# Dividing and transposing an attention batch's weights one step later

**Trace summary.** How to read it: one execution, slowest core, us unless ns; L and a number is a source line. 1 busy time by engine, 2 the same in 40 slices (tenths; PEclk the granted TensorE clock), 3 DMA queues, 4 the chain that set the end, 5 groups by cost and what they waited for, 6 DMA issues and landing times.

```text
span 1571.1 us, 29186 instructions
## 1 busy us (share of the span) xinstructions
PE 1537.3 (98%) x10808; PEld 1357.8 (86%) x10808; DVE 761.3 (48%) x1418; ACT 647.3 (41%) x1362; POOL 614.4 (39%) x629
## 2 busy tenths in 40 slices
PE   6979999999999999999999999999999999999999
PEld 3548889898989889898999989898988898989898
DVE  4774545445454544446444534444534544544343
ACT  4665444444454544444433323333323333323232
POOL 1336434434343434434454434433433433432222
PEclk9989999999999999999999999999999999999999
DMA  9982212212121212112336456547456546544642
GB/s 378 401 311 68 97 54 77 73 56 90 37 96 30 84 53 82 67 63 102 129 136 261 156 231 221 210 163 286 166 202 246 204 169 261 193 195 177 232 182 106
DMA packets 63082, 249.24 MB, mean 159 GB/s; under 512 B 5392, under 2 KB 22800, under 8 KB 46864
## 3 DMA queue, kind: packets, MB, share of 16 engines
q1 hardware_dynamic: 62992, 248.01, 41.9%
HBM read 200.28 MB, written 47.71 MB: 158 GB/s over the span
## 4 chain that ended last, share of the span: by engine, by line
PE 92%; DVE 4%; ACT 2%; issue 1%; DMA 1%; POOL 0%; SPq 0%; DVEq 0%; ACTq 0%
PE ps L1548 25%; PE ps L1526 22%; PE ps L1163 19%; PE ps L1176 18%; PE ps L220 3%; PE ps L129 1%; DVE max L686 1%; PE ps L834 1%; PE ps L845 1%; PE ps L801 0%; DVE sum L724 0%; DVE a L716 0%; PE ps L154 0%; DVE max L713 0%; PE ps L775 0%
## 5 line engine op out<-in xcount | busy, mean ns | idle before, releaser
L1548 PE MATMUL ps<-w_down,h_part 128*128 128x512 f32 x1728 | 428.7, 393 | 0.0
L1365 POOL TENSOR_TENSOR h_part<-c,h_part 128x384 fp32r<-128x384 f32 x192 | 210.2, 1099 | 470.1 <-ACT h_part L1394 470.1
L1526 PE MATMUL ps<-x,w_up 128*128 128x384 f32 x2016 | 383.2, 336 | 0.3 <-issue 0.2
L1548 PEld LDWEIGHTS ps<-w_down,h_part 128*128 128x128 f32 x1728 | 321.5, 188 | 58.3
L1526 PEld LDWEIGHTS ps<-x,w_up 128*128 128x128 f32 x2016 | 357.4, 188 | 16.6 <-issue 1.0
L1163 PEld LDWEIGHTS ps<-h_part,w_rest 128*128 128x128 f32 x2304 | 313.3, 188 | 54.8 <-issue 50.0
L1163 PE MATMUL ps<-h_part,w_rest 128*128 128x288 f32 x2304 | 346.4, 299 | 1.5 <-DVE y_out L1119 1.4
L1176 PE MATMUL ps<-a_part,m_part 128*128 128x288 f32 x2304 | 337.9, 295 | 5.7 <-DVE hid L1127 3.7
L1176 PEld LDWEIGHTS ps<-a_part,m_part 128*128 128x128 f32 x2304 | 315.4, 188 | 10.2 <-DVE hid L1127 5.0
L1046 POOL TENSOR_TENSOR h_part<-hid,h_part 128x288 fp32r<-128x288 f32 x192 | 160.5, 836 | 359.9 <-ACT h_part L1084 359.9
L1127 DVE TENSOR_TENSOR hid<-hid,ps 128x288 f32<-128x288 f32 x192 | 86.4, 450 | 283.0 <-ACT hid L1082 283.0
(11 more groups left out here) (93 smaller groups left out, 955.9 us busy)
## 6 DMA issues: line engine op xcount, KB each, us to landing
w_up<-w2d SPq DMA_DIRECT2D x48, 1792.0 KB, 7.2
w_down<-w2d SPq DMA_DIRECT2D x48, 1024.0 KB, 7.4
w2d<-ring SPq DMA_DIRECT2D x56, 256.0 KB, 2.0
k<-kT SPq DMA_DIRECT2D x8, 1152.0 KB, 11.5
q<-qT SPq DMA_DIRECT2D x8, 1152.0 KB, 11.7
yT<-y_out SPq DMA_DIRECT2D x16, 576.0 KB, 3.0
x_raw<-yT SPq DMA_DIRECT2D x6, 1536.0 KB, 10.4
v<-v SPq DMA_DIRECT2D x8, 1024.0 KB, 12.2
```

Source lines behind the costliest of these rows:

```text
L1365: nc.gpsimd.tensor_tensor(part[:, 1, :], c[:, k, :], part[:, 0, :].bitcast(F32), ALU.subtract).then_inc(h_lo, 1)
L1526: last = nc.tensor.matmul(bank(pair, j), W.tile(pair, j, w, k), xin.x[turn][:, j, x, k, :], start=(k == 0 and q == 0), stop=(k == 1 and q ...
L1548: last = nc.tensor.matmul(ps[:, t, :], h_part[:, pair % 2, k, h, at:at + P], W.down[:, pair % 2, f, w * BANK:w * BANK + BANK], start=(pair ...
```

**Old kernel.**

| what | before |
|---|---|
| time, median of 3 runs | 1571.08 us (1570.69 to 1573.1) |
| the profiled execution's own time | 1572.93 us |
| its span in the profile | 1571.1 us |
| TensorE busy | 1537.3 us (98%) |
| VectorE, ScalarE, GpSimd busy | 761.3, 647.3, 614.4 us |
| mean granted clock of TensorE | 0.992 |
| transfers in the first three 1/40 slices of the span | 378, 401, 311 GB/s |

**Task.**

```python
def sm_attn(qq, kk, vv):
    s = scale * np.matmul(qq, kk.transpose(0, 1, 3, 2))
    s = s - np.max(s, axis=-1, keepdims=True)
    a = np.exp(s)
    a = a / (np.sum(a, axis=-1, keepdims=True) + 1e-09)
    return np.matmul(a, vv)
p_packed = sm_attn(p, k, v)                # q, k, v (8, 8, 576, 64), p (8, 8, 32, 64)
out = sm_attn(q, p_packed, p_packed)
...
xn = x / rms * rms_g                       # x (4608, 512)
g = xn @ w_gate                            # (512, 1536)
x = g * sigmoid(g) * (xn @ w_val) @ w_out
...
h = x @ w_in                               # (512, 2048)
out = (h * sigmoid(1.702 * h)) @ w_out
```

**Patch.** The sums, the quotients and the transposes of a batch's weights move partly or wholly into the following step. The buffer of exponentials a2 is doubled and aT is tripled; one inverse a step covers the units 0 and 1 of batch b and the unit 2 of batch b - 1. The banks of PSUM are dealt out differently, and the order of the lists changes on all engines. The last batch's sums and quotients run inside the first half block of the first MLP, whose slots for the other work are moved; the norm's refinement and scaling for the first half block go from VectorE to GpSimd, a step earlier, and half of the first batch's weights is copied in SBUF instead of being loaded back from DRAM. ScalarE's list, which follows the same order, and SyncE's, where a batch's weights are stored two steps later instead of one and v is asked for before k, are left out of the diff below.

```diff
-    aT1, = s.map.row(s.map.Y, ("aT1", [P, NE, S], F32))
-    aT = (aT0, aT1)
+        ("inv2", [P, NC, H], F32))
+    aT1, aT2 = s.map.row(s.map.Y - 256, ("aT1", [P, NE, S], F32), ("aT2", [P, NE, S], F32))
+    aT, a2 = (aT0, aT1, aT2), (a2_even, a2_odd)
     s1_ps = ps[:, 3:3 + 2 * NE, :]
-    l_ps = ps[:, 5:5 + NE, :]
+    l_ps = (ps[:, 0:NE, :], ps[:, 3:3 + NE, :])
     ps = [ps[:, i, :] for i in range(8)]
     L_BANKS = (0, 1, 2)
-    T2_BANKS = (0, 2, 2)
-    T1_BANKS = (7, 3, 4)
+    T2_BANKS = (2, 0, 3)
+    T1_BANKS = (7, 5, 6)
     PK_BANK = 7
     X0_BANK = SS0_BANK = 1
-    M0_BANKS = ([ps[3], ps[4]], [ps[5], ps[6]])
-    X0_AT = {B - 5: (0, 1), B - 4: (2, 3)}
-    SUM0_AT, SCALE0_AT = B - 3, B - 2
+    M0_BANKS = [ps[5], ps[6]]
+    X0_AT = {B - 6: (0, 1), B - 5: (2, 3)}
+    SUM0_AT, ROOT0_AT, SCALE0_AT = B - 4, B - 3, B - 2
...
+    def back_sum(dve, b, j):
+        cs, n = unit2(j)
+        if b == 0 and j == 0:
+            dve.wait_ge(sum2_set, 1)
+        dve.wait_ge(exp2_done, NU * b + j + 1)
+        at = slice(cs[0], cs[-1] + 1)
+        e = a2[b % 2][0:n, at, :].rearrange("p c (h k) -> p (c h) k", k=NP)
+        nc.vector.tensor_reduce(sum2[0:n, at, :].rearrange("p c h -> p (c h)"), e, AX.X,
+                                ALU.add).then_inc(sum2_done, 1)
+    def back_inverse(dve, i, sums, at):
+        if i > 0:
+            dve.wait_ge(a2_done[1], min(i, B - 1))
+        dve.wait_ge(sum2_done, sums)
+        nc.vector.tensor_scalar(sum2e[:, at, :], sum2[:, at, :], ATT_EPS, None, ALU.add).then_inc(sum2e_done, 1)
+        dve.wait_ge(sum2e_done, i + 1)
+        nc.vector.reciprocal(inv2[:, at, :], sum2e[:, at, :]).then_inc(inv2_done, 1)
+    def quotient(pool, b, j, i):
+        cs, n = unit2(j)
+        pool.wait_ge(inv2_done, i + 1)
+        e = a2[b % 2][0:n, cs[0]:cs[-1] + 1, :].rearrange("p c (h k) -> p (c h) k", k=NP)
+        r = inv2[0:n, cs[0]:cs[-1] + 1, :].rearrange("p c h -> p (c h)")
+        nc.gpsimd.tensor_tensor(e, e, r.unsqueeze(2).broadcast_to([n, len(cs) * H, NP]),
+                                ALU.mult).then_inc(a2_done[j], 1)
+    def last_sums(dve, part):
+        if part == 0:
+            back_sum(dve, B - 1, 0)
+            back_sum(dve, B - 1, 1)
+        else:
+            back_sum(dve, B - 1, 2)
+            dve.wait_ge(a2_done[2], B - 1)
+            back_inverse(dve, B, NU * B, slice(0, NC))
+    def last_quotient(pool, j):
+        quotient(pool, B - 1, j, B)
...
         front_pkg(0)
         for b in range(B):
-            if b == B - 1:
-                scale.split_lo(pool, 0, 0)
-            for j in range(NU):
-                quotient(b, j)
+            if b == SCALE0_AT:
+                scale.refine(pool, nc.gpsimd, 0)
+                scale.scale(pool, nc.gpsimd, 0, 0)
             if b + 1 < B:
                 front_pkg(b + 1)
+            else:
+                scale.split_lo(pool, 0, 0)
+            if b >= 1:
+                quotient(pool, b - 1, NU - 1, b)
+            if b == 1:
+                pool.wait_ge(aT_done[0], 1)
+                pool.wait_ge(aT_done[1], 1)
+                nc.gpsimd.tensor_copy(s.a_raw[:, 0, :, :], aT[0][:, :, 0:HALF]).then_inc(s.a_in[0], 16)
+            if b + 1 < B:
+                quotient(pool, b, 0, b)
+                quotient(pool, b, 1, b)
...
         def step(b):
+            back_sub(b, 0)
             if b + 1 < B:
                 front_inverse(b + 1)
+            if b >= 1:
+                back_sum(dve, b - 1, NU - 1)
             if b == B - 1:
-                scale.refine(dve, nc.vector, 0)
-                scale.scale(dve, nc.vector, 0, 0)
-            back_sub(b, 0)
+                back_inverse(dve, b, NU * b, slice(NC - 1, NC))
             back_sub(b, 1)
             if b == B - 1:
+                back_sub(b, 2)
                 chunk_lo(M0_AT[b])
-            back_sum(b, 0)
+                return
+            front_pk(b + 1)
+            back_sum(dve, b, 0)
+            back_sum(dve, b, 1)
+            back_inverse(dve, b, NU * b + 2, slice(0, NC))
+            if b == ROOT0_AT:
+                scale.inverse(dve, 0)
             if b + 2 < B:
                 front_max(b + 2)
             if b == SUM0_AT:
                 scale.mean(dve, 0, ps[SS0_BANK])
-            if b == SCALE0_AT:
-                scale.inverse(dve, 0)
-            if b + 1 < B:
-                front_pk(b + 1)
             back_sub(b, 2)
-            back_sum(b, 1)
-            back_sum(b, 2)
             if b == B - 2:
                 chunk_lo(M0_AT[b])
...
+        def t2(b, j):
+            transpose_a2(pe, b, j, ps[T2_BANKS[j]])
         def step(b):
             pe.wait_ge(pkT_done, b + 1)
             pe.wait_ge(q_in[b % 2], uses(b))
-            pe.wait_ge(exp1_done, min(NE * b + 2 * NE, NE * B))
+            if b >= 2:
+                pe.wait_ge(aT_done[1], b - 1)
+            if b >= 1:
+                pe.wait_ge(sub2_done, NU * b - 1)
+            if b - 1 in X0_AT:
+                pe.wait_ge(s.squared, X0_AT[b - 1][1] + 1)
+            if b - 1 == SUM0_AT:
+                pe.wait_ge(s.mean_done, 1)
             s2(b, 0)
             if b + 1 < B:
                 t1(b + 1, 0)
             pe.wait_ge(lT_done, 2 * b + 1)
-            if b >= 1:
-                pe.wait_ge(aT_done, NU * b - NU + 1)
             turn(b, 0)
+            pe.wait_ge(exp1_done, min(NE * b + NE + 1, NE * B))
             s2(b, 1)
             if b >= 1:
-                transpose_a2(pe, b - 1, 1, ps[T2_BANKS[1]])
+                pe.wait_ge(sub2_done, NU * b)
+                t2(b - 1, 0)
             if b + 1 < B:
                 t1(b + 1, 1)
                 t1_rest()
             pe.wait_ge(lT_done, 2 * b + 2)
-            if b == SCALE0_AT:
-                pe.wait_ge(s.mean_done, 1)
             turn(b, 1)
+            if b >= 2:
+                t2(b - 2, NU - 1)
             if b >= 1:
-                pe.wait_ge(aT_done, NU * b - NU + 2)
-                transpose_a2(pe, b - 1, 2, ps[T2_BANKS[2]])
-            if b + 2 < B:
-                pe.wait_ge(a1T_done, 3 * b + 6)
-                s1(b + 2)
-            if b == SUM0_AT:
-                pe.wait_ge(sub2_done, NU * b + 2)
-                scale.total(pe, 0, ps[SS0_BANK])
-            if b in M0_AT:
-                pe.wait_ge(s.pkg_in, 16)
-                if b + 1 < B:
-                    pe.wait_ge(a1T_done, 3 * b + 6)
-                folded.up(pe, 0, M0_AT[b], M0_BANKS[M0_AT[b]])
-            if b >= 1:
-                pe.wait_ge(aT_done, NU * b)
-            turn(b, 2)
+                pe.wait_ge(sub2_done, NU * b + 1)
+                t2(b - 1, 1)
             if b + 1 < B:
                 p1(b + 1)
                 if b in X0_AT:
                     pe.wait_ge(s.a_in[0], 16)
                     pe.wait_ge(s.pk_in, 16)
                     pe.wait_ge(sub2_done, NU * b + 2)
                     x(X0_AT[b][0])
+            if b + 2 < B:
+                if b >= 2:
+                    pe.wait_ge(aT_done[NU - 1], b - 1)
+                s1(b + 2)
+            if b == SUM0_AT:
+                pe.wait_ge(sub2_done, NU * b + 2)
+                scale.total(pe, 0, ps[SS0_BANK])
+            if b == B - 2:
+                chunk_up(b)
+            if b + 1 < B:
                 tp(b + 1)
-                transpose_a2(pe, b, 0, ps[T2_BANKS[0]])
                 if b in X0_AT:
                     x(X0_AT[b][1])
+            if b >= 1:
+                pe.wait_ge(aT_done[0], b)
+            turn(b, 2)
+            if b == B - 1:
+                chunk_up(b)
+                pe.wait_ge(aT_done[NU - 1], b - 1)
+                t2(b - 1, NU - 1)
+        def chunk_up(b):
+            pe.wait_ge(s.pkg_in, 16)
+            if M0_AT[b] > 0:
+                pe.wait_ge(s.m_lo, NE * M0_AT[b])
+            folded.up(pe, 0, M0_AT[b], M0_BANKS)
...
-    FRESH = Slots(start=2, chunk={0: 2, 1: 3, 4: 4, 6: 5}, x=(2, 3), total=5, inverse=6, refine=7, scale=8, split=9)
+    FRESH = Slots(start=2, chunk={0: 2, 2: 3, 5: 4, 7: 5}, x=(3, 4), total=6, inverse=8, refine=9, scale=9, split=10)
+    SUMS_AT = {3: 0, 4: 1}
+    QUOTIENT_AT = {5: 0, 6: 1, 7: 2}
...
+                    if f in QUOTIENT_AT:
+                        late.quotient(pool, QUOTIENT_AT[f])
...
+                if first and h == 0 and f in SUMS_AT:
+                    late.sums(dve, SUMS_AT[f])
```

More of the change, by code:

```diff
@@ L31 @@
 Left = namedtuple("Left", "down copy_act copy_dve store all_read y_read products_read")
-Late = namedtuple("Late", "transpose copy store scores_read copied")
+Late = namedtuple("Late", "sums quotient transpose copy store scores_read copied")
 class Map:
@@ L105, in __init__ @@
         self.chain, self.scaled, self.a_hi, self.a_lo = sem("chain"), sem("scaled"), sem("a_hi"), sem("a_lo")
-        self.a_stored = [sem("a_stored0"), sem("a_stored1")]
+        self.a_stored = [sem("a_stored0"), sem("a_stored1"), sem("a_stored2")]
         self.pk_stored = [sem("pk_stored0"), sem("pk_stored1")]
@@ L411, in two @@
```

(170 more changed lines are left out.)

7 lines of the change are left out of this document (removed).

**Effect.** The kernel needs nearly the same time, 0.47% more.

| what | before | after |
|---|---|---|
| time, median of 6 runs each | 1571.71 us (1570.47 to 1573.43) | 1579.49 us (1576.12 to 1581.01) |
| ratio after to before | | 1.0047, 95% interval 1.0034 to 1.006 |
| span of the profiled execution | 1571.1 us | 1579.2 us |
| first product of the MLP starts at | 105.6 us | 116.3 us |
| mean granted clock of TensorE, 30 to 60 us | 1.00 | 0.89 |

What follows compares the result with a forecast made beforehand. In the attention no engine alone set the pace: VectorE was busy 26.91 of 30 us, TensorE 26.58, transfers at a share of 1.03. Terms 7 + 4 - 2 = 9 us less gave 1562 us, range 1555 to 1570.

Steps and rivals of the forecast that it cites:

- TensorE's work, 8.7 us, is then the floor of a step; 0.8 to 1 us less in each of eight: Attention's eight steps: with transposes working on the batch before, TensorE's 8.7 us bounds a 9.83 us step; 7 us gained.
- The last step's sums and quotients move into the MLP, worth 4 us: Attention's end: sums after 107 us and quotients enter the MLP's first half block, taken to begin at 112.24 us; 4 us gained.
- The late quotients and sums delay the first half block by 2 us: MLP's first half block: GpSimd's three late quotients and VectorE's sums delay it, taking back about 2 us.
- Quicker steps soon wait for loads: Attention: transfers already full, 10.5 us a batch at 408 GB/s; the last step's q can't arrive before about 85 us.
- The strongest other way: Loads bind from the first steps, late quotients hold up GpSimd's weight splitting: gain spent, 3 us added, 1574 us; slower 0.07.

**Why the prediction was wrong.**

It said 1562 us, 9 us faster; measured were 1579.5 us, 7.8 us slower.

The main cause: in the new order TensorE runs out of instructions while the load queues are full, and the prediction's sum has no term for that. Its instructions come in blocks of 256, transfers of 16384 bytes: the gaps lie multiples of 256 instructions apart in its list, to within one instruction, each ends some 1.3 us after such a transfer, and with 32 waits put at the head of the list they moved by 32 instructions in the work. Twice in the attention the next block was late, and TensorE stood still for 4.60 and 2.13 us in the middle of a run of products with nothing to wait for; the kernel before had 0.38 and 0.48 us of this. The granted clock fell to half behind the long gap (0.51 over 7 us). With the loads of q and v left out from the third batch on, which halved the transfers' share (1.03 to 0.51) and left TensorE's work as it was, the gaps vanished and the changed kernel took 1570.4 us, 9.1 us less; the kernel before gained 0.8 us or less, to 1571.8.

Open is why these blocks came late. The kernel before ran at the same share of 1.03 and lost little at its borders, and no run moved its borders. With few loads and the row maximum put first, one gap of 1.04 us stood where the transfers' share was 0.01. So full transfers made the stops long, but they are not all of it: the order, or where the borders fall in it, has a part too, and no run shows what sets the time at which a block is asked for.

The Trainium skill ("Runtime: NRT & Kernel Launch", instruction fetch mechanics) has the block of 256 instructions and its own queue, and calls the cost of a border mostly hidden. The first agrees with the places of the gaps; the second did not hold at the two borders where TensorE stood still for 4.60 and 2.13 us.

Point by point:

- "TensorE's work, 8.7 us, is then the floor of a step; 0.8 to 1 us less in each of eight" failed. Only the first step was that short, 8.67 us where it was 12.75, and it has no earlier batch's quotients to transpose. Without the gaps the next took 9.62 us, as good as the 9.83 of before: TensorE no longer waits 0.94 us for the packed product, but 1.6 us for the exponentials of the next batch's packed scores, whose maximum now stands behind two sums and the inverse on VectorE (behind one sum and one inverse before). The step looked at what the old wait would give back and not at what the new order would wait for. Putting the maximum first cut that wait to 0.65 us and made TensorE wait 1.2 to 2.5 us for the quotients instead; with few loads the kernel was 7.5 us slower for it.
- "The last step's sums and quotients move into the MLP, worth 4 us" failed in its sign. It took 112.24 us for the MLP's start, but its first product stood at 105.6 us already, and at 112.24 us TensorE had waited 2.46 us for VectorE. In the new order the stretch from the last transpose of a packed product to the MLP's first product took 11.15 us instead of 8.81, and from the sixth such transpose it was 39.3 us, where it was 32.4 us (73.18 to 105.6). TensorE waits 2.46 us for the norm's mean, since the next scores are now written to the bank that holds its sum, and 2.13 us behind the root, which was put ahead of the attention's own work. With root and inverse back at the end of their step (and few loads) the wait behind the root was gone and two steps took 25.2 instead of 28.4 us; the rest of this loss was not isolated.
- "The late quotients and sums delay the first half block by 2 us" was wrong the other way: from the MLP's first product to the second half block's first product with w_out it took 60.6 us (116.3 to 176.9), before 63.7 (105.6 to 169.3), so 3.1 us of the 10.7 by which the MLP began later came back.
- "Quicker steps soon wait for loads" named the right resource and the wrong victim. The sum took nothing off for it. TensorE waits for no load of q, k or v after its first product; the full transfers held up its instructions.
- The strongest other way, full transfers that spend the gain, was the right side, but with the wrong mechanism and at 1574 us.

Even without the late blocks the change would have been worth little: 1570.4 against 1571.8 us with few loads in both, and the runs of the two overlap.

**What to carry to other kernels.**

A gap of TensorE in the middle of a run of products, released by "issue", beside an instruction packet that lands just before its end, is a late block of instructions; look for it where many small products run, above all while the transfers are at a share of 1, and count the instructions between the gaps. Before a step is priced at the busiest engine's work, follow the new order's own chain once round the loop: the wait that is taken away can be replaced by the next one, here 0.94 us by 1.6 us, so that the step took 9.62 us instead of 9.83.

**What the runs showed of the hardware.**

- A late block cost up to 4.60 us with the transfers at a share of 1.03, and none was seen in the attention of three of the four kernels with few loads (share 0.51 and 0.65 between 30 and 60 us in the two that differ in nothing else); in the fourth (the maximum first) one of 1.04 us stood in the products with the keys, where the share was 0.01.
- Waits for a semaphore that is long set are not free: 128 of them delayed TensorE's first product from 6.45 to 15.44 us, 32 did not delay it (6.18 us). In the trace they start 0.11 us apart.
